# A local-global attention, routed experts and an ELU layer on one core: the third slot's rows transposed earlier, the fourth slot's rows gathered earlier, and TensorE's slot loop turned by one step

**Profiler page.** The page is one execution under the profiler, slowest core; times in us unless marked ns, Lnnn a source line. Parts: engine busy times, 40 slices in busy tenths (PEclk is TensorE's granted clock), DMA queues, the critical chain, the costliest instruction groups (busy, mean ns, idle before and its releaser), DMA issues.

```text
span 833.5 us, 17225 instructions
## 1 busy us (share of the span) xinstructions
PE 790.6 (95%) x5117; PEld 647.1 (78%) x5118; DVE 431.5 (52%) x1137; ACT 406.7 (49%) x942; POOL 123.8 (15%) x248
## 2 busy tenths in 40 slices
PE   4999999988999999999989999999999899999994
PEld 3676776666888888878878888888899788889993
DVE  2677678687574554583276553334344243443441
ACT  5989997234444544563265544333433343334332
POOL 8343543101111110111100001000100100001001
PEclk9999999999999999999999999999999999999998
DMA  9777675661163563685174011001101100001001
GB/s 190 185 171 176 164 169 171 210 249 51 56 222 107 198 223 110 233 295 168 39 239 126 15 38 39 1 21 31 50 1 39 53 1 1 26 26 51 0 26 39
DMA packets 106209, 87.69 MB, mean 105 GB/s; under 512 B 75508, under 2 KB 77044, under 8 KB 106164
## 3 DMA queue, kind: packets, MB, share of 16 engines
q1 hardware_dynamic: 94212, 67.89, 28.1%
q0 software_dynamic: 8112, 17.57, 6.1%
q10 hardware_dynamic: 3840, 1.62, 0.8%
HBM read 71.59 MB, written 15.20 MB: 104 GB/s over the span
## 4 chain that ended last, share of the span: by engine, by line
PE 85%; ACT 4%; issue 3%; DVE 3%; POOL 2%; DMA 1%; ACTq 1%; POOLq 0%; DVEq 0%
PE ps L1619 23%; PE ps L1609 22%; PE ps L1508 13%; PE ps L1531 12%; PE ps L1520 2%; PE ps L1360 2%; PE ps L1326 2%; PE ps L1283 2%; PE ps L1306 2%; PE ps L1355 1%; PE ps L1490 1%; PE ps L1588 1%; ACT scores L696 1%; DMA x_row<-x_rows,early_rows 1%; ACT weights_hi L706 1%
## 5 line engine op out<-in xcount | busy, mean ns | idle before, releaser
L852 ACT ACTIVATE h_relu<-ps 128x384 f32<-128x384 f32 (+1 forms) x80 | 42.7, 534 | 168.9 <-DVE h_min L1255 164.8
L1609 PE MATMUL ps<-x2T_hi,weights_hi 128*128 128x384 f32 (+1 forms) x320 | 115.0, 359 | 3.7 <-issue 3.0
L1609 PE MATMUL ps<-x2T_hi,weights_lo 128*128 128x384 f32 (+1 forms) x320 | 114.6, 358 | 0.0
L1609 PE MATMUL ps<-x2T_lo,weights_hi 128*128 128x384 f32 (+1 forms) x320 | 114.2, 357 | 0.0
L1619 PE MATMUL ps<-weights_hi,elu_hi 128*128 128x512 f32 x272 | 108.1, 397 | 0.6 <-DVE weights_lo L941 0.6
L1619 PE MATMUL ps<-weights_lo,elu_hi 128*128 128x512 f32 x272 | 107.6, 395 | 0.0
L1619 PE MATMUL ps<-weights_hi,elu_lo 128*128 128x512 f32 x272 | 107.2, 394 | 0.0
L1259 DVE SCALAR_TENSOR_TENSOR h_relu<-h_min,h_relu 128x384 f32<-128x384 f32 (+1 forms) x80 | 48.9, 612 | 90.7 <-ACT h_min L853 90.7
L1255 DVE TENSOR_SCALAR h_min<-ps 128x384 f32<-128x384 f32 (+1 forms) x80 | 48.6, 608 | 77.6 <-PE ps L1609 77.6
L1262 DVE TENSOR_TENSOR elu_lo<-h_relu,elu_hi 128x384 fp32r<-128x384 f32 (+1 forms) x80 | 48.9, 611 | 50.9 <-ACT elu_hi L855 50.9
L660 POOL DMA_INDIRECT out_rows_all<-out_rows,out_rows_numbers x17 | 16.6, 975 | 373.5 <-ACT out_rows L869 371.0
(11 more groups left out here) (260 smaller groups left out, 1454.9 us busy)
## 6 DMA issues: line engine op xcount, KB each, us to landing
stage_a<-in_moe_w SPq DMA_DIRECT2D x64, 256.0 KB, 3.8
stage_b<-in_moe_w SPq DMA_DIRECT2D x48, 256.0 KB, 5.1
y_sorted<-y_row POOLq DMA_DIRECT2D x20, 256.0 KB, 2.4
x_rows<-x_tiles SPq DMA_DIRECT2D x4, 1024.0 KB
expert_raw<-in_moe_w SPq DMA_DIRECT2D x4, 1024.0 KB, 9.1
q_rows<-in_q_l SPq DMA_DIRECT2D x30, 128.0 KB, 3.0
v_windows<-in_v_l SPq DMA_DIRECT2D x15, 256.0 KB, 3.3
k_rows<-in_k_l SPq DMA_DIRECT2D x28, 128.0 KB, 2.9
```

The costliest lines, as they stand in the source:

```text
L852: act.activation(rl[:, f % 2, 0:w], bank(U_B[f % 2], w), ACT.Relu).then_inc(s_rl, 1)
L1609: a = pe.matmul(bank(U_B[f % 2], w), wt[:, k * F2 + f * P:k * F2 + (f + 1) * P], x[:, k, 0:w], start=(k == 0 and x is x2h[z] and wt is wh) ...
```

**Old kernel.**

- median of 3 runs: 834.67 us (834.33 to 835.84)
- the profiled execution's own time: 835.37 us
- its span in the trace: 833.5 us
- TensorE matmuls (PE) busy: 790.6 us, 95% of the span
- VectorE (DVE) / ScalarE (ACT) / GpSimd (POOL) busy: 431.5 / 406.7 / 123.8 us
- share of TensorE in the chain that ended last: 85%
- granted clock of TensorE, mean: 0.989 of full speed

**Reference program.**

```python
x = attention(...)                        # 2304 x 512
logits = x @ w_gate
e_idx = np.argmax(logits, axis=1)
gate_w = softmax(logits)[arange, e_idx]
eom = 1 / (1 + exp(-(x @ w_output_gate)))
for e in range(8):
    mask = e_idx == e
    h = np.maximum(x[mask] @ w1[e], 0.0)  # 512 -> 1024
    ye = h @ w2[e]                        # 1024 -> 512
    out[mask] = gate_w[mask, None] * eom[mask, e, None] * ye
h = out @ w_in                            # 512 -> 2048
g = np.where(h > 0, h, np.exp(np.minimum(h, 0)) - 1)
result = g @ w_out                        # 2048 -> 512
```

**Change tried.** TensorE transposes the third slot's rows (slot_T(2)) ahead of slot_hT(1) and of the second product of the sort, which makes the gates; ScalarE's split of them goes ahead of slot_hth(1), and VectorE's ahead of four small operations on the slot table. GpSimd gathers the fourth slot's rows before it waits for the table, not in the first iteration of its loop, and its loop begins one slot later. TensorE's loop body now begins with slot_hT(s-1) instead of ending with slot_hT(s); what that leaves out at the start and the end stands ahead of and behind the loop.

```diff
@@ -619,7 +619,7 @@
                 if not isinstance(s, int):
                     pool.wait_ge(s_Tx, s)
 
-                    pool.wait_ge(s_pm, s - 2)
+                    pool.wait_ge(s_pm, s - 3)
                     nc.gpsimd.tensor_tensor(pmark[:, 1:2], pmark[:, 0:1], pmark[:, 0:1], ALU.add).then_inc(s_pm, 1)
@@ -642,10 +642,12 @@
             pool.wait_ge(s_xst, 16 * (B + 1 - EARLY))
             load_x(EARLY)
+            load_x(EARLY + 1)
             pool.wait_ge(s_table, 1)
             pool.wait_ge(s_yst, 16 * YPAD)
             last = pool.value_load(table[0:1, 4, 0:1], min_val=TT - 1, max_val=SLOTS - 1)
-            with pool.Fori(1, SLOTS) as s:
+            store_y(0)
+            with pool.Fori(2, SLOTS) as s:
                 with pool.If(s <= last):
                     load_x(s + 2)
                     store_y(s - 1)
@@ -812,8 +814,8 @@
             slot_relu(1)
             for n in range(HALF):
                 expert1_hi(n)
+            slot_xth(2)
             slot_hth(1)
-            slot_xth(2)
             for n in range(HALF, PIECES):
                 expert1_hi(n)
             slot_relu(2)
@@ -1167,11 +1169,11 @@
             link(dve.tensor_tensor(ge[:, :, :], sl_s, cx_b, ALU.is_ge))
+            slot_xtl(EARLY)
             link(dve.tensor_tensor(t1[:, :, :], ge[:, :, :], bd[:, :].unsqueeze(1).to_broadcast([1, SCOLS, E]), ALU.mult))
             link(dve.tensor_reduce(sf[:, 0, :], t1[:, :, :], AX.X, ALU.add))
             link(dve.tensor_tensor(sf[:, 0, :], sf[:, 0, :], iota_s128[0:1, 0:SCOLS], ALU.add))
             link(dve.tensor_scalar(sf[:, 0, :], sf[:, 0, :], float(PADROW), None, ALU.min))
-            slot_xtl(EARLY)
             link(dve.tensor_reduce(sf[:, 1, :], ge[:, :, :], AX.X, ALU.add))
@@ -1533,10 +1535,10 @@
             def slot(s):
+                slot_hT(s - 1)
                 slot_H(s)
                 slot_T(s + 1)
                 slot_Y(s - 1)
-                slot_hT(s)
 
@@ -1571,11 +1573,13 @@
             slot_H(1)
             sort(3, 4, SR_B, ohr, rhs_id)
             slot_Y(0)
+            slot_T(2)
             slot_hT(1)
             pe.wait_ge(s_row, EARLY + 1)
             sort(7, 7, SG_B, ohr, rhs_g)
-            slot_T(2)
-            slot(2)
+            slot_H(2)
+            slot_T(3)
+            slot_Y(1)
             pe.wait_ge(s_table, 1)
             last = pe.value_load(table[0:1, 4, 0:1], min_val=TT - 1, max_val=SLOTS - 1)
             with pe.Fori(EARLY + 1, SLOTS) as s:
@@ -1593,6 +1597,7 @@
+            slot_hT(last)
             sort(10, 11, OR_B, ohr2, rhs_o)
             pe.wait_ge(s_xtl, last + 2)
```

**Predicted.** TensorE was taken to bound the kernel, busy without a gap for long stretches from the fourth slot on. The terms -1.4 - 1.5 + 0.9 = -2.0 us took 834.67 to 832.6 us, range 830.7 to 834.3.

**Effect.** The edit hardly moved the run time (-0.3%).

The kernel with the change takes 833.63 us (median of 20 runs, 828.66 to 835.40) against 835.85 us for the kernel before in the same number of runs (832.60 to 839.47). The ratio is 0.997, with a 95% interval of 0.9956 to 0.9983: about 2.5 us or 0.3% faster (the medians lie 2.2 us apart). Single executions of one kernel lie several microseconds apart, so the traces are compared over stretches of their own.

What follows compares the result with a forecast made beforehand.

Steps and rivals of the forecast that it cites:

- The pause of 1.46 us ahead of the third slot's h: Third slot, TensorE: hT of slot 1 and the gates' sort cover the two splits, so the idle time goes; worth 1.4 us.
- The wait of 1.50 us for the fourth slot's gather: Fourth slot's transpose: the gather, issued after the third slot's transpose, lands near 191 us, before h ends; worth 1.5 us.
- The sum of the two: Third and fourth slots: the gains of 1.4 and 1.5 us were both counted in full in the total.
- The turned loop: End of the slot loop: iterations passed over ahead of the last slot's hT delay ScalarE's x2T_hi by an estimated 0.9 us.
- The way to a slower time: Turned loop: 1.39 us at its end plus tenths in each of 17 iterations, together 5 us, giving 836.8 us; slower 0.05.

**Why the prediction was right, and where its terms were off.**

The kernel became 2.5 us faster by the ratio (0.997, interval 0.9956 to 0.9983), 2.6 us by the two traces, where 2.0 us were forecast: direction and mechanism held, though the terms were off in size. The forecast time, 832.6 us, was counted from 834.67 us, the median of three runs; over 20 runs the kernel before took 835.85 us and the changed one 833.63 us, so it is the difference that should be compared. The main cause is that two pauses of TensorE, ahead of the third slot's h and of the fourth slot's transpose, went, 3.30 us together, and that what follows moved along: TensorE has one more pause up to the end of the slots, for the weights of an expert, and it came 3.32 us earlier at the same length (1.80 us before, 1.83 us after). 0.68 us were given back behind the slot loop. The misses of the terms go the same way, 0.40 us won more and 0.22 us given back less than forecast, so the traces show 2.6 us where the sum said 2.0 us.

- **The pause of 1.46 us ahead of the third slot's h was to go, since hT of the second slot and the gates' sort would cover the two splits.** Right. The low split ended at 188.59 us and h started at 188.69 us with no idle time. The forecast was 1.4 us; counted from the first slot's y, h came 9.29 us later before and 7.74 us later after, 1.55 us less.
- **The wait of 1.50 us for the fourth slot's gather was to go, since it is issued ahead of the table.** Right. The gather went out at 187.98 us instead of 194.13 us, and the transpose started at 194.36 us without a wait. The stretch from the third slot's h to the fourth's shrank from 14.23 us (190.12 to 204.35) to 12.48 us (188.69 to 201.17), 1.75 us. Both terms were read from the bracketed idle times, which end at the modelled end of the last product; without a wait the next row starts 0.07 us (the third slot's h) and 0.16 us (the fourth slot's transpose) before that end. These 0.23 us and the 0.06 us rounded away from the first pause make up 0.29 us of the 0.40 us between 2.9 and 3.30 us.
- **The sum of the two was taken as plain addition, which holds only because both were moved.** The prediction did not say so. With the transpose moved alone the kernel took 835.81 us against 835.48 us: TensorE reached the next wait earlier and waited 2.77 us there, since the gather still hung on the table, and the granted clock then fell to 0.54. With the gather moved alone the stretch shrank by 1.74 us (834.02 us in all). With both, and the loop as before, it shrank by 3.29 us (832.95 us in all). So the transpose is worth 1.55 us with the gather moved and 0.27 us, up to the start of the fourth slot's transpose, without it.
- **The turned loop was to cost an estimated 0.9 us at its end.** Right in kind, 0.68 us in size. TensorE passes over six iterations ahead of the last slot's hT instead of behind it; hT then started 0.49 us behind the modelled end of the last y but one, where it used to start 0.16 us ahead of it, ScalarE's split of it came 1.59 us instead of 0.91 us behind that end, and the chain to the dense layer runs through ScalarE. With TensorE's loop cut to the slots in use, the dense layer's second half came 17.98 us behind that y, as before the change (17.97 us), against 18.65 us with it. The prediction gave no working for the 0.9 us. What sets the size is how far TensorE's sequencer, which passes over the iterations, is ahead of the products when it comes to them. Its compare-and-branch records of the six iterations stand 0.74 us apart both times, in the kernel before (first row) and in the changed one (second row):
```profile
L1582 PEldq COMPARE_BRANCH  x6: 213/213/215, 418.1 to 421.8; - x6
```
```profile
L1586 PEldq COMPARE_BRANCH  x6: 213/213/215, 412.9 to 416.6; - x6
```
Before, the first of them came 2.9 us ahead of the end of hT (420.96 us), and 1.39 us of the passing over showed as idle time; with the change it came 3.9 us ahead of the end of the y (416.78 us), and 0.49 us showed.
- **The way to a slower time was that each turn of the loop would lose some tenths at a table load behind a short transpose.** It did not happen: eleven turns took 137.58 us against 137.72 us before. The order of TensorE's work through the loop is the same before and after, and turning it neither helped nor hurt there: with both moves and the loop as before they took 137.57 us.

The traces close as follows: 0.12 us later at the first slot's y (attention and the first h, which the change does not touch), -3.30 us up to the fourth slot's h, -0.13 us in the loop, +0.68 us behind it, +0.03 us to the end, together -2.60 us, as the spans have it (833.5 and 830.9 us). What stays open is why the turns are 0.013 us shorter wherever the gather is early, and why, in the kernel with both moves whose loop was not turned, one load of a table value into a register of VectorE took 670 ns instead of 311 ns (310 ns in the kernel before); by its place in the sequence it put the dense layer's second half 18.33 us behind the last y but one instead of 17.97 us.

ScalarE's own passed-over iterations stand in the same chain. One lasts 0.57 us in this trace, from one compare-and-branch on line 832 to the next (rows of the chain of waits); below them all six such records of that stretch, with their lengths in ns:
```profile
418.76 0.05 ACTq L832
...
419.33 0.05 ACTq L832
```
```profile
L832 ACTq COMPARE_BRANCH  x6: 50/50/50, 418.8 to 421.6; - x6
```
The Trainium skill, page "Advanced Engine Details and Errata", section "Control Flow Timing", gives about 108 ns for a compare-and-branch and about 51 ns for a plain branch. The records differ from that by engine, 50 ns on ScalarE here and 213 ns on TensorE above, and a whole iteration, with its register work and the pauses put down to issue, is 0.57 us on the one and 0.74 us on the other; the measured figures decide.

**What to carry to other kernels.**

When TensorE is busy without a gap behind a place, a pause taken away at that place is worth its full length, but look for the next wait first and ask what sets it: here the transpose alone brought almost nothing, because the next wait hung on a table and not on TensorE; the gather alone brought 1.7 us, and both moves together 3.3 us. Iterations that a loop passes over are not free for whoever waits behind them: work that another engine waits for belongs ahead of them. A turned loop whose cyclic order stays the same changes only its two ends, so cost those.

**What the runs showed of the hardware.**

- A longer wait of TensorE can cost twice. Behind 2.77 us of waiting the granted clock was 0.54 over the next 3.4 us, and the work that followed took 1.55 us more; behind the 1.50 us wait of the kernel before it stayed at 1.00. The Trainium skill, page "TensorE: Matmul & The Clock Gate", Part 1, has two levels of the array's clock, 1.2 and 2.4 GHz, the lower one after idleness. The trace agrees, with the lower level behind a wait: behind the 2.77 us wait y products first follow each other every 0.43 us, from 201.78 us on every 0.23 us.
- The same pause does not always lower the clock. Each of the six traces has a pause of 1.8 us ahead of the h of one slot, for the weights of the next expert. Behind it the 24 products took 7.40 to 7.41 us in three (before, changed, both moves with the loop not turned) and 5.86 us in the other three. These rows are from the chains of waits of the kernel before and of the one with the gather alone:
```profile
356.64 7.40 PE ps L1508 x24
```
```profile
357.15 5.86 PE ps L1510 x24
```
That is 1.54 us between two executions at one place where the two kernels do the same work, as much as either of the two waits that the change removes. The traces of the kernel before and of the changed one have 7.40 and 7.41 us there, so it does not enter their difference. A time of one execution can't judge a change of this size.
- Passing over an iteration of a loop costs the sequencer 0.74 us on TensorE and 0.57 us on ScalarE in these traces, and on TensorE it is hidden as far as the sequencer is ahead of the products: of six iterations 1.39 us showed where it was 2.9 us ahead and 0.49 us where it was 3.9 us ahead.
